# Quarter loads behind each consumed chunk of an expert layer, and gate stacking on three engines in another order

## The diff under test

Each quarter of piece 11 is now followed by a quarter (256 rows, 512 KB) of each of pieces 12, 13 and 14, whose slots have the same chunk free at that time. Piece 15 comes behind them in four quarters, once `second(0)` has ended. `second(1)` waits for quarters. In the dense layer the second copy of g's high part is made by GpSimd instead of ScalarE. `gated(1)` comes after `up(0)` and `up(1)`; the stackings of ScalarE and VectorE for quarters 1 to 3 of g come just before step j = 2, 4 and 6; and the calls of `up` and `gated` within the first token chunk stand elsewhere.

```diff
--- before.py
+++ after.py
@@ -162,7 +162,7 @@
...
         s_h1, s_h1s, s_hT, s_hTs = sem("s_h1"), sem("s_h1s"), sem("s_hT"), sem("s_hTs")
         s_o, s_os, s_oT, s_oTs = sem("s_o"), sem("s_os"), sem("s_oT"), sem("s_oTs")
-        s_g, s_ghi, s_glo, s_gsa, s_gs = sem("s_g"), sem("s_ghi"), sem("s_glo"), sem("s_gsa"), sem("s_gs")
+        s_g, s_ghi, s_glo, s_gsa, s_gsp, s_gs = (sem(n) for n in ("s_g", "s_ghi", "s_glo", "s_gsa", "s_gsp", "s_gs"))
         s_whi = sem("s_whi")
...
@@ -175,7 +175,7 @@
...
         l_v = [sem(f"l_v{i}") for i in range(VB)]
         l_w = {p: sem(f"l_{p[0]}_{p[1]}") for p in pieces[:12]}
-        l_w2 = {(p, i): sem(f"l_{p[0]}_{p[1]}_{i}") for p in pieces[12:] for i in range(2)}
+        l_w2 = {(p, i): sem(f"l_{p[0]}_{p[1]}_{i}") for p in pieces[12:] for i in range(4)}
         l_win = [sem(f"l_win{i}") for i in range(NC)]
...
@@ -239,6 +239,10 @@
...
             sp.wait_ge(s_logit, B)
             weight(pieces[10])
+            def second_rows(p, i):
+                sp.dma_start(w_sb[p][:, 2 * i:2 * i + 2, :], t["w2"][p[1]][256 * i:256 * i + 256, :]
+                             .rearrange("(c p) f -> p c f", p=128)).then_inc(l_w2[p, i], 16)
+
             p = pieces[11]
...
@@ -246,12 +250,11 @@
...
                     sp.wait_ge(s_h1, 2)
                 sp.dma_start(w_sb[p][:, c, :], t["w1"][p[1]][128 * c:128 * c + 128, :]).then_inc(l_w[p], 16)
-            for i in range(2):
-                for p in pieces[12:]:
-                    if i == 0 and p == pieces[15]:
-                        sp.wait_ge(s_o, 1)
-                    sp.dma_start(w_sb[p][:, 4 * i:4 * i + 4, :], t["w2"][p[1]][512 * i:512 * i + 512, :]
-                                 .rearrange("(c p) f -> p c f", p=128)).then_inc(l_w2[p, i], 16)
+                for q in pieces[12:15]:
+                    second_rows(q, c)
+            sp.wait_ge(s_o, 1)
+            for c in range(NC):
+                second_rows(pieces[15], c)
             sp.wait_ge(s_h1, 4)
...
@@ -282,6 +285,12 @@
...
                 pool.wait_ge(l_k[u % KB], 16 * (u // KB + 1))
                 pool.tensor_scalar(k[:], k[:], SCALE, 1.0, ALU.mult, ALU.mult).then_inc(s_k, 1)
+            for f in range(4):
+                pool.wait_ge(s_ghi, f + 1)
+                for i in range(4):
+                    cols = slice(512 * f + 128 * i, 512 * f + 128 * i + 128)
+                    ins = pool.tensor_copy(g_stack[32:64, cols], g4[f % 2][32 * i:32 * i + 32, 0, :])
+                ins.then_inc(s_gsp, 1)
 
...
@@ -502,8 +511,8 @@
...
                         if hf == 0 and c == 0:
                             pe.wait_ge(l_w[p], 16)
-                        if hf == 1 and c % 4 == 0:
-                            pe.wait_ge(l_w2[p, c // 4], 16)
+                        if hf == 1 and c % 2 == 0:
+                            pe.wait_ge(l_w2[p, c // 2], 16)
                         ins = pe.matmul(bank[5][32 * q:32 * q + 32, :], hT[:, c, 32 * q:32 * q + 32],
...
@@ -552,13 +561,13 @@
...
             gated(0)
             pe.wait_ge(s_cst, B + 1)
-            gated(1)
 
...
                 if k == 0 and i % 2 == 0:
                     pe.wait_ge(s_gsa, i // 2 + 1)
+                    pe.wait_ge(s_gsp, i // 2 + 1)
                     pe.wait_ge(s_gs, i // 2 + 1)
...
@@ -571,7 +580,8 @@
...
             up(0)
             up(1)
-            up(2)
+            gated(1)
+            first_up = {1: 2, 2: 3, 5: 4, 6: 5, 9: 6, 10: 7, 11: 8, 13: 9, 15: 10}
             for k, (c0, w) in enumerate(chunks):
...
@@ -591,11 +601,12 @@
...
                         if f == 15:
                             ins.then_inc(s_y, 1)
-                    if k == 0 and f in (1, 5):
-                        gated(2 + f // 4)
-                    j = 8 * k + f // 2 + 3
-                    if f % 2 == 1 and j < NUP:
-                        up(j)
+                    if k == 0 and f in (3, 7):
+                        gated(f // 4 + 2)
+                    if k == 0 and f in first_up:
+                        up(first_up[f])
+                    if k and f % 2 == 1 and 8 * k + f // 2 + 3 < NUP:
+                        up(8 * k + f // 2 + 3)
 
...
@@ -687,19 +698,16 @@
...
                 for i in range(4):
                     cols = slice(512 * f + 128 * i, 512 * f + 128 * i + 128)
-                    act.copy(g_stack[0:32, cols], g4[f % 2][32 * i:32 * i + 32, 0, :])
-                    ins = act.copy(g_stack[32:64, cols], g4[f % 2][32 * i:32 * i + 32, 0, :])
+                    ins = act.copy(g_stack[0:32, cols], g4[f % 2][32 * i:32 * i + 32, 0, :])
                 ins.then_inc(s_gsa, 1)
...
             w_high(0)
             g_first(0)
-            g_first(1)
             for j in range(NUP):
                 w = chunks[j // 8][1]
-                if j in (1, 3, 5):
-                    w_high((j + 1) // 2)
-                if j in (2, 4):
-                    g_first(j // 2 + 1)
+                if j in (2, 4, 6):
+                    g_first(j // 2)
+                    w_high(j // 2)
                 act.wait_ge(s_up, j + 1)
...
@@ -919,6 +927,7 @@
...
                 if f >= 2:
                     dve.wait_ge(s_gsa, f - 1)
+                    dve.wait_ge(s_gsp, f - 1)
                 part, src = g4[f % 2], bank[3 - f % 2][:, 0:128]
...
@@ -930,7 +939,6 @@
...
 
             g_last(0)
-            g_last(1)
 
...
@@ -941,10 +949,10 @@
...
                 k, i = divmod(j, 8)
                 w = chunks[k][1]
+                if j in (2, 4, 6):
+                    g_last(j // 2)
                 if j in (0, 2, 4, 6):
                     w_low(dve, j // 2)
-                if j in (2, 4):
-                    g_last(j // 2 + 1)
                 if k >= 2 and i == 0:
...
```

## The computation

```python
logits = x @ phi                      # phi [512, 32], 4 slots for each of 8 experts
slot_input = softmax_over_tokens(logits).T @ x
for e in range(8):
    h = np.maximum(slot_input[e] @ w1[e], 0.0)    # w1[e] [512, 1024]
    slot_out[e] = h @ w2[e]                       # w2[e] [1024, 512]
x = softmax_over_slots(logits) @ slot_out
h = np.maximum(x @ w_in, 0.0)         # w_in [512, 2048]
y = (h * h) @ w_out                   # w_out [2048, 512]
```

## Baseline

| | |
|---|---|
| time, median of 3 runs | 433.82 us (433.02 to 434.97) |
| the profiled execution | 438.34 us, span 436.5 us |
| TensorE matmul busy | 371.1 us (85%) |
| VectorE, ScalarE busy | 197.8 us, 183.8 us |
| GpSimd busy | 12.5 us |
| mean granted TensorE clock | 0.956 |
| DMA | 72.17 MB, mean 165 GB/s |
| chain that ended last | PE 77%, DMA 7%, issue 7%, ACT 4%, DVE 4% |

### Its profile

How to read it: one execution, slowest core, us unless ns; L and a number is a source line. 1 busy time by engine, 2 the same in 40 slices (tenths; PEclk the granted TensorE clock), 3 DMA queues, 4 the chain that set the end, 5 groups by cost and what they waited for, 6 DMA issues and landing times.

```text
span 436.5 us, 10577 instructions
## 1 busy us (share of the span) xinstructions
PE 371.1 (85%) x4502; PEld 274.3 (63%) x4517; DVE 197.8 (45%) x431; ACT 183.8 (42%) x527; POOL 12.5 (3%) x21
## 2 busy tenths in 40 slices
PE   2598687688588578996587899999999999999997
PEld 1376465465355463331265688888888888888885
DVE  0266556356356344430365634444535344434433
ACT  0786555357455110110666643443443443443432
POOL 1100100001000000000000000000000000000000
PEclk9999999699999865999979999999999999999999
DMA  8929959695895695799970000010101010000101
GB/s 280 413 100 350 389 216 337 252 358 213 281 358 146 197 406 197 274 391 387 386 261 0 2 16 33 0 50 0 49 2 48 2 38 11 26 24 2 48 0 72
DMA packets 27390, 72.17 MB, mean 165 GB/s; under 512 B 2128, under 2 KB 2384, under 8 KB 27344
## 3 DMA queue, kind: packets, MB, share of 16 engines
q1 hardware_dynamic: 27344, 71.51, 44.6%
HBM read 67.04 MB, written 4.46 MB: 164 GB/s over the span
## 4 chain that ended last, share of the span: by engine, by line
PE 77%; DMA 7%; issue 7%; ACT 4%; DVE 4%; SPq 1%; ACTq 0%; DVEq 0%
PE bank L589 14%; PE bank L590 14%; PE bank L591 14%; PE bank L303 4%; PE bank L313 4%; PE bank L479 4%; DMA w_in<-w_in 4%; PE bank L327 3%; PE bank L566 3%; PE bank L352 2%; DMA q_sb<-qT 2%; PE bank L379 2%; PE bank L340 2%; PE bank L507 2%; PE bank L297 1%
## 5 line engine op out<-in xcount | busy, mean ns | idle before, releaser
L589 PE MATMUL bank<-w_hi,h_hi 128*128 128x512 f32 x272 | 107.9, 397 | 5.6 <-DVE h_lo L956 5.6
L590 PE MATMUL bank<-w_lo,h_hi 128*128 128x512 f32 x272 | 106.7, 392 | 0.0
L591 PE MATMUL bank<-w_hi,h_lo 128*128 128x512 f32 x272 | 106.6, 392 | 0.0
L706 ACT ACTIVATE relu_sb<-bank 128x512 f32<-128x512 f32 (+1 forms) x72 | 41.3, 574 | 106.6 <-PE bank L566 106.5
L954 DVE CAST h_hi<-sq_sb 128x512 fp32r<-128x512 f32 (+1 forms) x72 | 29.7, 412 | 112.0 <-ACT sq_sb L710 112.0
L589 PEld LDWEIGHTS bank<-w_hi,h_hi 128*128 128x128 f32 x272 | 51.5, 189 | 14.9 <-DVE h_lo L956 6.5
L591 PEld LDWEIGHTS bank<-w_hi,h_lo 128*128 128x128 f32 x272 | 51.3, 189 | 11.1
L590 PEld LDWEIGHTS bank<-w_lo,h_hi 128*128 128x128 f32 x272 | 51.8, 190 | 8.2
L956 DVE TENSOR_TENSOR h_lo<-sq_sb,h_hi 128x512 fp32r<-128x512 f32 (+1 forms) x72 | 47.7, 663 | 2.5
L608 ACT ACTIVATE p_sb<-bank,stat 128x128 f32<-128x128 f32 x128 | 45.9, 389 | 0.0
L710 ACT ACTIVATE sq_sb<-relu_sb 128x512 f32<-128x512 f32 (+1 forms) x72 | 43.8, 609 | 2.3
(11 more groups left out here) (133 smaller groups left out, 352.6 us busy)
## 6 DMA issues: line engine op xcount, KB each, us to landing
w<-w SPq DMA_DIRECT2D x11, 2048.0 KB, 13.0
v_sb<-v SPq DMA_DIRECT2D x16, 896.0 KB, 6.7
w<-w SPq DMA_DIRECT2D x8, 1024.0 KB, 11.0
k_sb<-kT SPq DMA_DIRECT2D x16, 336.0 KB, 6.8
y<-y_sb SPq DMA_DIRECT2D x17, 256.0 KB, 2.0
q_sb<-qT SPq DMA_DIRECT2D x16, 256.0 KB, 6.1
w_raw<-w_out SPq DMA_DIRECT2D x4, 1024.0 KB, 14.8
w_in<-w_in SPq DMA_DIRECT2D x4, 1024.0 KB, 14.9
```

The source lines that it names most:

```text
L589: pe.matmul(y[:], hh, wh, start=(f == 0), stop=False, skip_group_check=True)
L590: pe.matmul(y[:], hh, wl, start=False, stop=False, skip_group_check=True)
L591: ins = pe.matmul(y[:], hl, wh, start=False, stop=(f == 15), skip_group_check=True)
L706: act.activation(relu_sb[j % 2][:, 0:2 * w], bank[4 + j % 3][:, 0:2 * w], ACT.Relu).then_inc(s_relu, 1)
```

## On the chip

The edit saved 1.4% of the run time.

The changed kernel takes 430.0 us (median of 12 runs, 426.28 to 437.55) against 435.12 us before (median of 12 runs, 433.02 to 440.39). The ratio is 0.9863, with an interval of 0.9821 to 0.9905: faster by some 1.4%. A second measurement on another chip gave 429.12 against 434.63 us, ratio 0.9898 (0.9841 to 0.9954). All ratios rest on the runs near a kernel's lowest time (on the chip of the first four experiments five of the 23 of the kernel before, and two of the six with the stacking and the order only), while all medians are of all runs.

What follows compares the result with a forecast made beforehand. The DMA queue, at some 390 GB/s, was taken to set the pace where the change acts. Loads (3.4 us) and stacking (about 2.5) bring the first product 6.0 us earlier; less 1.3 is 4.7, so 429.1 us, range 425.5 to 433.0.

Steps and rivals of the forecast that it cites:

- The loads: Last expert layers: w2 and w_in land about 4.8 us earlier, 1.6 us lost, so gated(0) starts some 3.4 us earlier.
- the catch: first(1): last quarter of w1 of expert 7 lands near 190 us, wanted at 188.4 us; 1.6 us lost.
- The start of the dense layer: gated(0) to first product with w_out: one half-size stacking ahead of the first ReLU gives about 2.5 us more.
- The first token chunk: Behind the first product with w_out: up(4) and up(6) wait for VectorE's late stacking, 1.3 us given back.
- The strongest other way: Dense layer: GpSimd's small copies far slower than ScalarE's, or TensorE stalls at stackings, clock lower; 436 us; slower 0.05.

Runs made afterwards that it cites:

- the first four experiments: Against the kernel before (median 437.67 us): quarter loads only 438.43 us; stacking and order only 429.88; changed with two pieces behind 423.6; changed without GpSimd 433.69.

## Review

### Why the prediction was right in its sum and wrong in two of its three terms

**The time.** 429.1 us was forecast with a range of 425.5 to 433.0, and 430.0 us measured; the forecast was a gain of 4.7 us from 433.8 us, and the medians of the comparison differ by 5.1 us (435.12 and 430.0). The sum held by luck: two errors of some 4 us cancelled. The main cause of the gain is the stacking of g in the dense layer: with the old loads and only the new stacking and order the kernel took 429.88 us where before took 437.67 us on the same chip (ratio 0.9751), and with only the quarter loads 438.43 us (1.0109). In the profiles of before and after it is worth 2.8 us at the start of the dense layer and 3.1 us in its first token chunk.

**The loads, forecast -3.4 us, measured +0.8 and +2.1 us.** The forecast rightly saw that the queue ran below its 390 GB/s from 172 to 183 us and that freeing 2 MB per chunk would close that gap: the slices of 118 to 294 GB/s became 390. It also named the catch, that the last quarter of w1 of expert 7 gets behind 12 others. The waits of `second(1)` for w2 went, as forecast: the call took 7.1 us instead of 12.4. But the catch was sized wrongly, at 1.6 us lost. `first(1)` took 13.7 and 15.2 us in two profiles of the changed kernel, against 7.1 us before, so 6.6 and 8.2 us were lost there. From the first matmul of `first(0)` to that of `gated(0)` the changed kernel took 44.3 and 45.6 us against 43.5 us before. Over all kernels profiled it was 43.0 to 44.2 us in the three profiles with the old loads and 42.7 to 45.6 us in the four with these quarter loads: nothing was left. Two terms were missing, and a third thing was not foreseen:

- The landing. The forecast put the last quarter 21.7 us after the start of `first(0)` (190 less 168.3), from 13 quarters at 390 GB/s, 17.5 us, counted from the issue of the first. It landed 25.0 us after that start (186.36 less 161.40), 21.3 us after the first issue at 165.10 us. The other 3.8 us are 2.4 us for the first quarter, which took 3.7 us from issue to landing where its bytes take 1.3, and 1.4 us in one place: the quarters landed 1.3 to 1.4 us apart, but the eighth came 2.85 us after the seventh, at 179.74 us. The trace of before shows the first of these costs: a quarter of 0.524 MB took 4.1 us from issue to landing (median of four). The Trainium skill (DMA: Bandwidth & Descriptors, "Anatomy of one DMA — SWDGE (gpsimd) path") gives about 2.0 us for it on another issuing path; the traces here have more on SyncE's queue, 2.8 us in that median.
- The clock. Behind waits of 4.2 us the granted clock was 0.50, and 58 matmuls took 8.41 and 10.01 us in the two profiles of the changed kernel, where the same 58 took 7.05 us at full clock in a run where ScalarE made both copies of g and the wait was 3.0 us. That is 1.4 and 3.0 us on top of the wait.
- The queue. The end of `first(1)` is what allows the loads of w_in and w_out. As it came late, w2 had landed before and the queue went down to 221, 69 and 320 GB/s in three slices: (169 + 321 + 70) times 2.25 us is 1.3 MB, 3.2 us of queue, two thirds of the 4.8 us that the early loads had won. In this kernel TensorE did not feel it: `gated(0)` waited 0.32 us, for VectorE's copy of the slot outputs and not for w_in.

That this place in the queue is the cause was shown by moving it: with the quarters of w2 of expert 6 behind w1 instead of between, `first(1)` took 8.2 us, the stretch fell to 39.7 us, the queue ran through, and the kernel took 423.6 us where the version with the old loads took 429.88 us. The 3.8 us less than before (43.5) are about what the forecast wanted; the loads could bring it, but not in this order.

**The start of the dense layer, forecast -2.5 us, measured -2.8 us.** This step held, and its working too: the first ReLU was forecast about 3.5 us after `gated(0)`. Before, the first ReLU stood on ScalarE behind two stackings of eight copies of 0.30 us and began 6.6 us after `gated(0)`; after, behind one of four copies, 3.6 us. The first product came 6.4 us after `gated(0)` instead of 9.1. Counted from `first(0)`, though, it came only 2.0 and 0.7 us earlier than before (52.6 us), not the 6 us forecast, since the loads gave nothing. The order alone (ScalarE keeping both copies) gave 7.2 us, GpSimd's copy alone 8.1 us, in a run in which `gated(1)` also waited 1.4 us less for w_in.

**The first token chunk, forecast +1.3 us, measured -3.1 and -2.4 us.** From the first product with w_out to up step 11 it took 36.1 us before and 33.0 and 33.7 us after. The forecast expected TensorE to be held up, since the up steps 4 and 6 wait for a stacking made late. It had not read where TensorE stood idle in this stretch before: 4.5 us, 3.9 of them in two waits for h_lo, each behind a stacking on ScalarE of eight copies (2.5 us). The second copies are half of these. With GpSimd making these, the idle time is 1.1 us in both profiles of the changed kernel. With the new order and without GpSimd it is 5.3 us and the stretch takes 36.1 us, as before; with GpSimd and the old order it is 2.0 us. So the gain of this stretch is GpSimd's. The order's own effect, where the forecast expected a loss, is 0.8 us more idle without GpSimd and 0.9 us less with it, hardly more than the 0.6 us by which two profiles with the same work in this stretch differ.

**The strongest other way.** GpSimd's copies were feared to be far slower than ScalarE's. They took 0.30 us each, like ScalarE's, four in 1.32 us beside 1.22. Nor did TensorE stall at each stacking: it stood idle for 1.1 us in the first token chunk, and its mean granted clock there was 0.93 and 0.91, against 0.96 before.

What stays open: how much of the run-to-run spread, 427.6 to 445.1 us for the kernel before on one chip, comes from the attention phase, where the eight profiles already differ by 8.2 us; it was not tried. Nor is it known why the mean granted clock in the first token chunk goes from 0.84 to 1.00 between the profiles, which moves that stretch too. The rest behind the first token chunk took 179.4 to 179.5 us in every profile, so nothing of the change or of the spread is there.

### What to carry to other kernels

When loads are moved forward in a queue, work out for each load that comes behind them when its first user wants it, and count the start and the landing as well as the bytes; a load that is needed first must be issued first, even if its slot comes free at the same time. A stall can cost more than its length, as the matmul clock may be low behind it, and it holds back the loads that the stalled engine allows. Small copies that stand on a busy engine inside the loop that feeds TensorE are worth handing to an idle one: read the idle time of TensorE in that stretch first, not only at its start.

### What the runs showed of the hardware that had not been expected

The clock behind nearly the same wait was not the same: after 4.23 us and 4.15 us the lower level held for 2 to 3 us and for some 6 us, and after 2.98 us in a third profile it did not fall at all (1.00 in the 2 us behind it):

```profile
190.62 7.05 PE L482 MATMUL bank<-w,slot_in 128*32 128x512 f32 x58 [2.98 <-DMA w<-w]
```

One quarter landed late in all five profiles with quarter loads: the gap before the eighth (in one profile the ninth) was 2.4 to 2.85 us, where the others around it were 1.3 to 1.4 us. The queue did not pause in it: in the changed kernel 5.12 MB had moved since the first issue when the eighth quarter landed, and eight quarters are 4.19 MB, so bytes of later quarters had gone ahead of its last ones. In all five a packet of 16 KB of another queue, that for instructions, took 1.0 to 1.1 us at that place. That it is the cause was not tried. In the changed kernel, in the DMA view of 176 to 178 us:

```profile
q8 instruction: 1, 0.02, 3.3%
```

VectorE's own copies of 32x128 slowed down while GpSimd copied beside it: 219 ns on average before and 268 ns after, over all 16, the first two of each four at 0.22 us and the last two at 0.32 us. Of GpSimd's four the second took 0.34 us and the others 0.28 to 0.29 us. In the changed kernel they are what the first up step waits for:

```profile
207.20 1.32 POOL L292 CAST g_stack<-g 32x128 fp32r<-32x128 f32 x4 [82.38 <-DVE g L932]
...
207.49 1.11 DVE L938 CAST g_stack<-g 32x128 fp32r<-32x128 f32 x4
...
208.78 0.71 PE L575 MATMUL bank<-c_stack,g_stack 96*128 96x256 f32 x4 [2.01 <-DVE g_stack L938]
```

With ScalarE making GpSimd's copies they took 220 ns in the same order of calls. The Trainium skill (SBUF — State Buffer, "SBUF: two separate sides") says that GpSimd and VectorE, in a mode that uses two ports, share a port pair as an exclusive lock, which the one that starts first holds for its whole instruction. A slowing of both agrees with sharing; whether VectorE's copies were in such a mode no run shows, and two of each four were not slowed at all while GpSimd copied, the other two by 0.10 us, a third of a copy of GpSimd's (0.30 us).
